# First key norms from squared raw keys on ScalarE and TensorE, first value scaling on ScalarE, first key products moved

### What is the reference?

```python
k_n = k / (np.linalg.norm(k, axis=-1, keepdims=True) + 1e-06)
for t in range(S):
    kt, vt, bt = (k_n[:, :, t], v[:, :, t], beta[:, :, t, None])
    y[:, :, t] = np.einsum('bhd,bhde->bhe', q[:, :, t], state)
    v_old = np.einsum('bhde,bhd->bhe', state, kt)
    state = state + bt[:, :, :, None] * np.einsum('bhd,bhe->bhde', kt, vt - v_old)
```

### Which lines change?

The squared norms of the first four tiles no longer come from the diagonal blocks. ScalarE squares each tile's raw keys into a free buffer, with the 32-column blocks reordered; TensorE takes 16 products, each with 128 columns of squares as the loaded weights and a 2-column table of ones and zeros as the moving side, and ScalarE copies the 32 sums out. On TensorE they stand behind the four diagonal steps, on ScalarE ahead of the first weights. All key products of tile 0 and their masks now stand ahead of the weights and the lanes; those of tile 1 go to lanes 10 and 18, with their masks behind lanes 11 and 19 instead of behind `turn_back`. The first two tiles' values are scaled by ScalarE, head by head, behind its weights.

```diff
@@ -91,6 +91,7 @@
         rbeta = sb("rbeta", [P, LN])
         norm = [sb(f"norm{i}", [P, LN]) for i in range(2)]
         gamma = sb("gamma", [P, LN])
+        head_of = sb("head_of", [P, 2])
         bp = [sb(f"bp{i}", [P, H, 2 * C]) for i in range(NB)]
@@ -200,7 +201,7 @@
-        GRAM_BANK = {(0, 1): 6, (1, 0): 2, (1, 1): 6, (2, 0): 2, (2, 1): 2, (3, 0): 2}
+        GRAM_BANK = {(0, 1): 6, (1, 0): 6, (1, 1): 6, (2, 0): 2, (2, 1): 2, (3, 0): 2}
         GRAM_PAIRS = (0, 3), (1, 2)
         def gram_ps(t, h):
@@ -217,6 +218,10 @@
         kd_first = [kd[0][:, :, :], kd[1][:, :, :], x2_sb[:, :, :].rearrange("p a x -> p (a x)")[:, E * N // P:E * N // P + HP * C].rearrange("p (h c) -> p h c", h=HP),
                     xt_blk[:, :, :].rearrange("p b i -> p (b i)")[:, 0:HP * C].rearrange("p (h c) -> p h c", h=HP)]
+        ksq = [bp[1][:, 2 * n:2 * n + 2, :].rearrange("p a c -> p (a c)").rearrange("p (h c) -> p h c", h=HP) for n in range(4)]
+        nsq_ps = psum[:, 7, 0:LN]
         def kd_of(t):
             return kd_first[t % (4 if t < 8 else 2)]
@@ -252,6 +257,7 @@
         diag_done, diag_out, low_turned, sq_done, norm_step, kv_scaled = map(
             sem, ("diag_done", "diag_out", "low_turned", "sq_done", "norm_step", "kv_scaled"))
         mask_step = sem("mask_step")
+        heads_told, keys_squared, nsq_done = map(sem, ("heads_told", "keys_squared", "nsq_done"))
         zeros_ready = sem("zeros_ready")
         gram_done, bp_ready, low_ready, inv_init, lane_step, xt_blk_ready = map(
             sem, ("gram_done", "bp_ready", "low_ready", "inv_init", "lane_step", "xt_blk_ready"))
@@ -324,6 +330,7 @@
                 eng.wait_ge(semaphore, value)
         SLOTS = 32
+        NORM = 17
@@ -400,6 +407,7 @@
         DIAG_AT = [8, 12, 16, 20]
+        FIRST_GRAM_AT = [10, 18]
         def schedule(s):
@@ -407,25 +415,20 @@
             for n in range(4):
                 s["diag"](0, n)
+            for n in range(4):
+                s["key_squares"](n)
             for e in range(2):
                 s["evict"](0, 1, e)
-            for n in range(2):
-                s["squares"](0, n)
-            for n in range(2):
-                s["weights"](n)
             s["turn"](0)
             for n in range(3):
                 s["norms"](0, n)
-            s["gram"](0, 0)
-            s["mask"](0, 0)
-            for n in range(2, 4):
-                s["weights"](n)
             s["spread"](0)
             s["begin"](0)
-            s["scales"](0)
-            s["gram"](0, 1)
-            s["mask"](0, 1)
-            s["scales"](1)
+            for a in range(2):
+                s["gram"](0, a)
+                s["mask"](0, a)
+            for n in range(4):
+                s["weights"](n)
             for k in range(Q - 1):
                 s["lanes"](0, k)
                 if k % 2 and 4 + k // 2 < WP:
@@ -435,14 +438,17 @@
                 if k == Q - 8:
                     for e in range(2):
                         s["evict"](1, 1, e)
-                if k == Q - 5:
-                    for a in range(2):
-                        s["gram"](1, a)
+                if k in FIRST_GRAM_AT:
+                    a = FIRST_GRAM_AT.index(k)
+                    s["gram"](1, a)
+                if k - 1 in FIRST_GRAM_AT:
+                    a = FIRST_GRAM_AT.index(k - 1)
+                    s["mask"](1, a)
             s["turn_back"](0)
+            for t in range(2):
+                s["first_scales"](t)
             for k in range(2):
                 s["rows"](k)
-            for a in range(2):
-                s["mask"](1, a)
             for p in range(NP + 1):
                 for x in range(SLOTS):
                     pair = 2 * p, 2 * p + 1
@@ -732,8 +738,8 @@
                     last = g.memset(tile_no[:, x:x + 1], float(x))
                 last.then_inc(tables_ready, 1)
-            def turn(g):
-                if g == 0:
+            def key_squares(n):
+                if n == 0:
                     other_consts()
             def place(p):
@@ -755,7 +761,9 @@
             def begin(n):
-                pool.wait_ge(sq_done, 2 * n + 2)
+                pool.wait_ge(sq_done, 2 * n + 1)
+                if n == 0:
+                    pool.wait_ge(mask_step, 1)
                 after(pool, xt_blk_ready, n)
                 g.memset(inv[:, :, :], 0.0).then_inc(inv_init, 1)
@@ -880,6 +888,19 @@
                             last = m(psum[cols, 4 + a, Q * x:Q * x + Q], k[rows, hp, keys], k[rows, hp, keys], start=True, stop=True)
                 last.then_inc(diag_done, 1)
+            def key_squares(n):
+                if n == 0:
+                    pe.wait_ge(heads_told, 1)
+                    pe.wait_ge(zeros_ready, 1)
+                pe.wait_ge(keys_squared, n + 1)
+                for hp in range(HP):
+                    x = 2 * (HP * n + hp)
+                    last = m(nsq_ps[:, x:x + 2], ksq[n][:, hp, :], head_of[:, :], start=True, stop=True)
+                if n == 3:
+                    last.then_inc(nsq_done, 1)
             def gram(t, a):
                 i, p = t % NB, (t - 2) // 2
@@ -888,11 +909,10 @@
                 if t == 0 and a == 0:
                     pe.wait_ge(zeros_ready, 1)
                     pe.wait_ge(diag_out, 2)
+                if t == 0 and a == 1:
+                    pe.wait_ge(sq_done, 1)
                 if t == 1:
-                    if a == 0:
-                        pe.wait_ge(w_split, WP)
-                    else:
-                        pe.wait_ge(bp_ready, H)
+                    pe.wait_ge(bp_ready, H + HP * a)
                 if t >= 2:
                     for u in range(2):
@@ -1178,6 +1198,32 @@
             act.wait_ge(consts_ready, 1)
             cp(minus, ident[:, :], scale=-1.0)
+            def key_squares(n):
+                act.wait_ge(kd_in[n], 16)
+                for hp in range(HP):
+                    blocks = kd_of(n)[:, hp, :].rearrange("p (a b c) -> p a b c", a=2, b=2)
+                    if not hp // 2:
+                        blocks = blocks[:, ::-1, :, :]
+                    if not hp % 2:
+                        blocks = blocks[:, :, ::-1, :]
+                    last = a_.activation(ksq[n][:, hp, :].rearrange("p (a b c) -> p a b c", a=2, b=2), blocks, ACT.Square)
+                last.then_inc(keys_squared, 1)
+                if n == 3:
+                    act.wait_ge(nsq_done, 1)
+                    cp(nsq[:, :], nsq_ps).then_inc(sq_done, 1)
+            def first_scales(t):
+                act.wait_ge(norm_step, NORM)
+                act.wait_ge(kv_in[t % NB], 16)
+                for a, by in ((1, norm[0]),):
+                    for h in range(H):
+                        x = kv_t[t % NB][:, a, D * h:D * h + D]
+                        last = cp(x, x, scale=by[:, lane(t, h):lane(t, h) + 1])
+                last.then_inc(kv_scaled, 1)
             def solve(t, b):
@@ -1305,6 +1351,10 @@
                 d.memset(u_sb[u][:, :], 0.0)
                 d.memset(state[u][:, :, :], 0.0)
             d.memset(psum[:, 6:8, :], 0.0).then_inc(zeros_ready, 1)
+            for a in range(2):
+                for e in range(2):
+                    last = d.memset(head_of[DP * a:DP * a + DP, e:e + 1], float(a == e))
+            last.then_inc(heads_told, 1)
             masks = [0]
             def mask(ins):
@@ -1341,14 +1391,13 @@
                 if n == 0:
                     dve.wait_ge(diag_out, diag_count(g, 1))
-                    after(dve, xt_blk_ready, g)
+                    dve.wait_ge(xt_blk_ready, g)
                     d.tensor_tensor(inv[:, :, :], dg[:, :, :], ident_in[:, :].unsqueeze(1).to_broadcast([P, LN, Q]),
                                     ALU.mult).then_inc(sq_done, 1)
                 else:
-                    dve.wait_ge(sq_done, 2 * g + 1)
+                    dve.wait_ge(sq_done, 2 * g)
                     d.tensor_reduce(nsq[:, :], inv[:, :, :], AX.X, ALU.add).then_inc(sq_done, 1)
-            NORM = 17
             NORM_PART = (0, 5, 12)
             def norms(g, part):
@@ -1361,7 +1410,7 @@
                     dve.wait_ge(norm_step, n[0])
                 if part == 0:
-                    dve.wait_ge(sq_done, 2 * g + 2)
+                    dve.wait_ge(sq_done, 2 * g + 1)
                 if part == 2 and g == 0:
                     dve.wait_ge(beta_in, 16)
```

More of the change, by code:

```diff
@@ L530, in steps @@
             names = [name for name, _ in CHAIN.values()]
-            names += ["mask", "diag", "evict", "squares", "norms", "spread", "begin", "scales", "gram", "turn", "lanes", "turn_back", "weights", "up", "lo", "down",
+            names += ["key_squares", "first_scales", "mask", "diag", "evict", "squares", "norms", "spread", "begin", "scales", "gram", "turn", "lanes", "turn_back", "weights", "up", "lo", "down",
                       "queries", "outputs", "rows", "scores", "first", "split", "x2", "choose", "rank", "place"]
@@ L783, in first @@
```

(6 more changed lines are left out.)

### Where does the old version spend its time?

The page is one execution under the profiler, slowest core; times in us unless marked ns, Lnnn a source line. Parts: engine busy times, 40 slices in busy tenths (PEclk is TensorE's granted clock), DMA queues, the critical chain, the costliest instruction groups (busy, mean ns, idle before and its releaser), DMA issues.

```text
span 792.8 us, 28609 instructions
## 1 busy us (share of the span) xinstructions
PE 761.8 (96%) x12073; PEld 696.8 (88%) x12073; DVE 544.1 (69%) x1347; ACT 353.0 (45%) x1018; POOL 121.7 (15%) x293
## 2 busy tenths in 40 slices
PE   5968999999999999999999999999999999999996
PEld 3547888999899999999999999999999989999996
DVE  7888888778677786778767687643424467777762
ACT  3734433534335343443434435253443555555551
POOL 2000000001020010201002010010102125544453
PEclk9989999999999999999999999999999999999999
DMA  8772121222301223122230211211005336777611
GB/s 280 244 240 73 31 73 47 89 69 70 102 24 68 69 68 103 42 69 76 69 95 24 68 50 52 85 43 49 22 25 196 119 124 211 217 234 229 216 30 32
DMA packets 48093, 79.82 MB, mean 101 GB/s; under 512 B 5788, under 2 KB 35666, under 8 KB 47968
## 3 DMA queue, kind: packets, MB, share of 16 engines
q1 hardware_dynamic: 44544, 73.07, 28.5%
q0 software_dynamic: 3424, 4.93, 2.2%
HBM read 66.55 MB, written 12.80 MB: 100 GB/s over the span
## 4 chain that ended last, share of the span: by engine, by line
issue 64%; DMA 12%; PE 9%; POOL 9%; DVE 5%; POOLq 1%; ACT 0%; SPq 0%; DVEq 0%
DMA id_table<-token,slot 5%; DMA out<-kv_t,ids_all 5%; POOL idle L707 3%; POOL kq_t L768 2%; DVE inv L1434 1%; DVE outer L1431 1%; POOL id_table L752 1%; POOL out L794 1%; PE psum L1030 1%; PE psum L1057 1%; PE psum L1081 1%; POOL kq_t L820 1%; PE psum L1059 1%; PE psum L1058 1%; DVE bp L1412 1%
## 5 line engine op out<-in xcount | busy, mean ns | idle before, releaser
L1057 PE MATMUL psum<-xt_hi,w_hi 128*128 128x256 f32 (+1 forms) x768 | 223.2, 291 | 2.7 <-DVE xt_lo L1589 1.0
L1058 PE MATMUL psum<-xt_lo,w_hi 128*128 128x256 f32 (+1 forms) x768 | 215.5, 281 | 0.0
L1059 PE MATMUL psum<-xt_hi,w_lo 128*128 128x256 f32 (+1 forms) x768 | 215.3, 280 | 0.0
L1227 ACT ACTIVATE h_raw<-psum 128x256 f32<-128x256 f32 x192 | 73.8, 384 | 313.4 <-PE psum L1059 311.7
L1479 DVE TENSOR_TENSOR h_lo<-h_raw,h_hi 128x256 fp32r<-128x256 f32 x192 | 81.5, 425 | 159.1 <-ACT h_hi L1228 157.0
L1057 PEld LDWEIGHTS psum<-xt_hi,w_hi 128*128 128x128 f32 x768 | 145.2, 189 | 10.8 <-DVE h_lo L1609 2.6
L1059 PEld LDWEIGHTS psum<-xt_hi,w_lo 128*128 128x128 f32 x768 | 146.1, 190 | 0.0
L1058 PEld LDWEIGHTS psum<-xt_lo,w_hi 128*128 128x128 f32 x768 | 145.5, 189 | 0.0
L1081 PE MATMUL psum<-w_hi,h_hi 128*128 128x394 f32 x384 | 138.1, 360 | 0.8 <-DVE h_lo L1479 0.8
L1083 PE MATMUL psum<-w_hi,h_lo 128*128 128x394 f32 x384 | 131.1, 341 | 0.0
L1082 PE MATMUL psum<-w_lo,h_hi 128*128 128x394 f32 x384 | 131.0, 341 | 0.0
(11 more groups left out here) (187 smaller groups left out, 1061.7 us busy)
## 6 DMA issues: line engine op xcount, KB each, us to landing
kq_t<-kq SPq DMA_DIRECT2D x24, 512.0 KB, 3.3
bp<-moe_w SPq DMA_DIRECT2D x24, 512.0 KB, 5.5
kv_t<-kv SPq DMA_DIRECT2D x24, 384.0 KB, 3.1
bp<-moe_w SPq DMA_DIRECT2D x24, 384.0 KB, 5.1
kd<-kq SPq DMA_DIRECT2D x20, 256.0 KB, 3.4
x_table<-x_sb SPq DMA_DIRECT2D x13, 392.0 KB, 3.2
out<-x_sb SPq DMA_DIRECT2D x12, 384.0 KB, 3.4
dg<-moe_w SPq DMA_DIRECT2D x8, 384.0 KB, 3.7
```

Of the source, the lines that this page charges most:

```text
L1057: m(out, hi, x_hi, start=first, stop=False)
L1058: m(out, hi, x_lo, start=False, stop=False)
L1059: return m(out, lo, x_hi, start=False, stop=last)
L1227: a_.activation(h_raw[i % 2][:, :], up_ps[i % 2][:, 0:G2], ACT.Silu)
```

### How long did it take before?

| | before |
|---|---|
| median of 3 runs | 797.79 us (796.81 to 798.81) |
| profiled execution, its own time | 794.83 us |
| its span | 792.8 us |
| TensorE (PE) busy | 761.8 us, 96% |
| TensorE weight load (PEld) busy | 696.8 us, 88% |
| VectorE (DVE) busy | 544.1 us, 69% |
| ScalarE (ACT) busy | 353.0 us, 45% |
| GpSimd (POOL) busy | 121.7 us, 15% |
| TensorE busy in the first three fortieths of the span (19.8 us each) | 5, 9, 6 tenths |
| VectorE busy in the same | 7, 8, 8 tenths |

### What happened to the run time?

Slower: a run takes 0.95% more time than it did.

| | before | after |
|---|---|---|
| median | 797.37 us (794.40 to 799.36, 6 runs) | 804.77 us (802.64 to 805.73, 6 runs) |
| ratio | 1 | 1.0095, 95% interval 1.0076 to 1.0115 |
| profiled execution, its own time | 794.83 us | 805.15 us |
| its span | 792.8 us | 803.5 us |
| TensorE busy | 761.8 us | 769.1 us |

The kernel became slower by 0.95%, 7.4 us between the medians. The profiled execution of before lies 2.5 us under its median, that of after 0.4 us over its own; so the traces differ by 10 us and not by 7.4.

What follows compares the result with a forecast made beforehand. VectorE's lanes and TensorE's weight splitting bound the first 55 us, with TensorE nearly full behind; late weights and about 5 us of mask waits, less 0.9 us, put the first carry 5.1 us late, for 803.0 us, range 798.8 to 806.5 us.

Steps and rivals of the forecast that it cites:

- the two masks of tile 1: VectorE ahead of lane 20: it waits about 5 us over both masks for the second tile's key products.
- The 16 products: TensorE behind the last diagonals: 0.25 to 0.45 us a product, some 5.6 us for all; norms start at about 16.5 us.
- The weights were to start: TensorE, behind ScalarE's copy and one rounding: weights start at about 17.6 us instead of 12.09 us.
- From the start of the weights to tile 1's last key product: TensorE: 27.8 us to piece 12, with the second tile's key products 29.3 us, against 31.1 us to piece 12 before.
- the slow start: TensorE's slow clock at the start of the weights: 2 us before, now spent on the squares instead.
- the forecast end of tile 1's last key product: TensorE: the last of the second tile's key products ends at about 46.9 us, then VectorE masks it (1.2 us).
- The way from lane 20 to the first carry: VectorE's last lanes to the first carry product: 12.9 us before, less 0.9 us without the masks behind the lanes.
- The way to the other side: Squares load at full speed, second tile's products not waited for: first carry 3 us sooner, 794.8 us; faster by over 0.3%: 0.12.
- the forecast shift of the first carry: Start of the state updates: first carry at about 60.1 us, 5.1 us late, a delay reaching the end whole.

### Why was the prediction right?

The forecast was 803.0 us, slower by 5.2 us than the 797.79 us known then, for 804.77 us measured, slower by 7.4 us. The main cause is the one it named: the 16 products of squared keys, and tile 0's key products, stand ahead of the weights on TensorE, so everything that VectorE needs from TensorE later comes late, and VectorE waits for it with lanes left to do. The weights started at 20.43 us instead of 12.09; VectorE waited 8.0 us at the two masks of tile 1, where about 5 us had been forecast; the first carry product, which begins the state updates, came 10.3 us later and the span of that execution grew by 10.7 us. In the profiled executions of all thirteen kernels the way from the first carry to the end is 736.5 to 738.7 us, so what is lost ahead of it stays lost.

The loss is shown three ways. With the 16 products done twice, TensorE's extra 6.8 us became 6.0 us of time in the medians, 7.8 us by the ratios to the kernel before. With TensorE's order untouched and only VectorE's masks and eviction put behind later lanes, the time was 798.48 us: the ratio to the kernel before fell from 1.0095 to 1.0040, although the norms were still late. And with nothing but tile 1's key products and masks moved, the kernel before lost 0.42% (799.33 us).

One other thing differs between the two traces: around the first carry the granted clock was 0.50 from 53.2 to 60.0 us before, and from 60.0 to 70.4 us after. It is not the loss: the kernel before with the values scaled by ScalarE had it at 0.50 from 52.8 to 63.0 us and took 795.65 us.

Point by point:

- The 16 products were put at 5.6 us, with their sums out at 16.5 us. They took 6.98 us and the norms started at 18.70 us. Of this 0.9 us is the diagonals, which ended at 11.5 us and not at 10.6, and 1.4 us the size of a product: 0.44 us instead of the 0.35 us taken as the mean of its range. That range, 0.25 to 0.45 us, does not follow from the rows it names: two loads of 0.34 or 0.19 us make 0.68 or 0.38 us a product. The sum had the clock rise during the products. It did not; with two weights split ahead of them they took 3.63 us.
- The weights were to start at 17.6 us and started at 20.43. Of these 2.8 us 2.2 are the late sums; the other 0.6 are tile 0's key products, which took 2.14 us at the lower clock and ended after ScalarE's rounding.
- From the start of the weights to tile 1's last key product I had 29.3 us, having booked the slow start on the squares. It took 31.4 us, 2.1 us more: the first weight piece was split at the lower clock once more (2.07 us for a product of 1.02 us), and ScalarE waited 1.67 us for a load where it had waited 1.11 us before. These are the terms that were too small: 2.2, 0.6 and 2.1 us make the 4.9 us between the forecast end of tile 1's last key product, 46.9 us, and the trace, 51.78; VectorE's second mask started at 52.03 us.
- The way from lane 20 to the first carry was forecast as 12.0 us and measured as 12.15 us (53.17 to 65.32).
- On VectorE nothing is gained ahead of the lanes: its squares took 2.44 us, but its wait for the sums is 3.83 us, and its first operation behind them took 1.01 us instead of 0.15 us. The lanes started at 26.92 us, against 26.06 us before. The scaling by ScalarE, done alone in the kernel before, made no measurable difference (795.65 us, interval of the ratio 0.9979 to 1.0009).
- The way to the other side, that TensorE's products would not be waited for, needs another order of VectorE, and even with it (798.48 us) the kernel stays 0.40% over the one before.

The range, 798.8 to 806.5 us, held the median. By the two traces alone the forecast shift of the first carry, 5.1 us, is half of the 10.3 us seen. Some 3 us of the 10.3 are chance, since these two executions lie 2.5 us under and 0.4 us over their medians, and TensorE's early stop ended 0.9 us later in the second. The mechanism was right; that the time came within 1.8 us of the forecast is in part luck, as the forecast's first carry, 60.1 us, was 5.2 us short of the trace's.

How much of the loss belongs to each part cannot be added up from runs of one part: with the squares back on VectorE 5.0 us of it stay (801.58 us against 796.56), and with tile 1's products and masks back 5.2 us (800.94 us against 795.70), together more than all of it; each part takes slack that the other needs too. In the run with the squares back tile 0's key products also had TensorE stand 3.27 us for their load, ahead of all the weights; no run has that move alone.

### What carries over to other kernels?

Work that is taken off the engine on the critical chain is free only if the engine that gets it has slack at that place in its queue: before the change TensorE was through with its 14 weights at 45 us and its diagonals just in time for an eviction at 46 us, and 7 us of products in front of them could not be hidden (done twice, they cost another 6.0 to 7.8 us). Where an engine waits in its queue with independent work behind, put the consumer later before moving any producer: in the changed kernel that alone was worth 4.4 to 6.3 us. And look for the small wait that can be removed without new work on the full engine: two key products side by side, an eviction put six lanes later and the value scaling on an idle ScalarE together gave 2.2 us (793.53 us against 795.70); the scaling alone gave nothing that could be measured.

### What did the runs show of the hardware?

The same 16 products (32 loads of 128 float32 columns, each with 2 moving columns) took 6.98 us behind the diagonals and 3.63 us behind two weight pieces, 0.218 and 0.113 us a load. The products at the slow rate did not end it: done twice they ran 13.81 us without a gap at that rate, and the first identity product of 512 columns behind them and tile 0's key products still took 1.62 us, against 1.02 us later. The factor is that between TensorE's two levels, 2.4 and 1.2 GHz, and two traces show the level itself. With six products ahead of the diagonals whose results nothing uses, the granted clock fell to 0.50 at 8.9 us, while TensorE stood still, and was 0.50 through all 6.99 us of the products and on to 22.5 us. With two weight pieces ahead it was 1.00 through the 3.63 us; it fell at 22.6 us, 0.6 us behind the last product and after tile 0's key products had begun, and came back at 26.0 us; an identity product took 1.02 us ahead of the squares and 2.07 us in that stretch.

In the other traces the column for the granted clock does not show the slow start: it stands at 1.00 in the change's first 60 us, at the slow products as well as at the fast ones behind them (columns: from, to, us; busy us and records; granted clock; share and GB/s of DMA):

```profile
11.50:18.40 6.90, 6.90 (x40) 1.00 0.94 360
22.30:26.00 3.70, 3.70 (x12) 1.00 0.25 76
```

There the level is read from one form of product at two places instead. The Trainium skill, in "TensorE: Matmul & The Clock Gate", section "LDWEIGHTS (loading the stationary operand)", gives the columns divided by 1.2 as the ns of a load, from which I estimate 107 ns for 128 columns. By that page the trace agrees at the higher clock (113 ns) and not at the lower (218 ns).

TensorE stopped for 1.6 to 3.8 us at the same place of its stream in the kernels without product records added ahead, 31 records into the fourth tile's diagonals, with nothing named that released it ("issue"). With 12 product records added ahead (the idle products) it came 19 records into these diagonals, and with 24 added (three tiles' squared keys) 6 into them; when it ended differed from trace to trace (10.09 us in that of before, 11.02 in that of after, 9.53 to 11.82 us over the kernels without added records). What it is no run shows; a forecast from one trace can be off by a microsecond or two at the very start because of it.

VectorE's first operation of the norms, on 128 by 32 numbers, took 1.01 us in the change, from 18.70 to 19.71 us. GpSimd's clearing of a tile, started by the same copy of ScalarE, ran from 18.72 to 19.67 us. The seven kernels in which the two started together all have the 1.01 us; in the other six, where the clearing ran at another time, the same operation took 0.13 to 0.15 us. So 0.9 us of the way to the lanes comes from this overlap; no run moves the clearing alone, and in the change VectorE waits longer than that later anyway.
